# Causal mix and two FFNs on one core: VectorE's and ScalarE's orders in blocks 0 and 1 rearranged

**Profiler page.** One profiled execution on the slowest core, in us unless ns is written; L12 is line 12 of the kernel. 1 busy time (PEld: TensorE's weight loads), 2 busy tenths in 40 slices (PEclk: granted clock), 3 DMA queues, 4 the chain that ended last, 5 costly groups with the idle time before them and its releaser, 6 DMA issues.

```text
span 1340.1 us, 18247 instructions
## 1 busy us (share of the span) xinstructions
PE 1301.5 (97%) x6942; PEld 1184.4 (88%) x6942; DVE 1190.9 (89%) x1145; ACT 1010.8 (75%) x1017; POOL 2.9 (0%) x9
## 2 busy tenths in 40 slices
PE   9769999999999999999999999999999999999988
PEld 7657999999999999999999999999999999999777
DVE  8956899998989899898998989999898989987997
ACT  3447787788787788778779778778878778878975
POOL 0000000000000000000000000000000000000000
PEclk9889999999999999999999999999999999999989
DMA  9200000000000100000000000000000010000000
GB/s 278 67 30 1 0 13 31 0 12 29 12 29 0 41 0 12 29 12 29 0 14 27 12 29 12 29 0 12 29 12 29 0 41 0 12 0 13 1 0 24
DMA packets 11233, 30.89 MB, mean 23 GB/s; under 512 B 1230, under 2 KB 5582, under 8 KB 10828
## 3 DMA queue, kind: packets, MB, share of 16 engines
q1 hardware_dynamic: 11212, 30.60, 6.9%
HBM read 24.31 MB, written 6.29 MB: 23 GB/s over the span
## 4 chain that ended last, share of the span: by engine, by line
PE 89%; DVE 6%; ACT 2%; issue 2%; DMA 0%; SPq 0%; DVEq 0%; ACTq 0%
PE y L372 46%; PE h L361 41%; DVE den L722 1%; PE y L361 1%; DVE late_g L760 0%; PE y L334 0%; PE h L334 0%; DVE den L729 0%; DVE num L713 0%; ACT num L560 0%; ACT inv L575 0%; DVE den L734 0%; DMA late_g<-in_x_dram 0%; DVE num L705 0%; DVE late_g L806 0%
## 5 line engine op out<-in xcount | busy, mean ns | idle before, releaser
L372 PE MATMUL y<-wout,g 128*128 128x192 f32 x2048 | 354.1, 326 | 1.2 <-ACT g L542 1.2
L372 PEld LDWEIGHTS y<-wout,g 128*128 128x128 f32 x2048 | 338.6, 190 | 10.5 <-ACT g L542 1.6
L372 PE MATMUL y<-wout,num 128*128 128x192 f32 x1920 | 332.5, 327 | 1.7 <-DVE num L741 1.5
L372 PEld LDWEIGHTS y<-wout,num 128*128 128x128 f32 x1920 | 316.1, 190 | 2.6 <-DVE num L741 1.8
L542 ACT ACTIVATE g<-h 128x1024 f32<-128x1024 f32 x128 | 131.5, 1027 | 169.2 <-PE h L361 168.5
L705 DVE TENSOR_TENSOR num<-num,sq 128x1024 f32<-128x1024 f32 x128 | 156.6, 1223 | 79.7 <-ACT num L560 79.7
L361 PE MATMUL h<-x_a_hi,win_a_hi 128*128 128x512 f32 x504 | 177.3, 433 | 27.9 <-ACT g L542 14.2
L550 ACT ACTIVATE sq<-h 128x1024 f32<-128x1024 f32 x124 | 126.8, 1022 | 71.4 <-PE h L361 70.9
L729 DVE SCALAR_TENSOR_TENSOR den<-den,inv 128x1024 f32<-128x1024 f32 x127 | 150.1, 1220 | 32.2 <-ACT inv L580 32.2
L722 DVE SCALAR_TENSOR_TENSOR den<-sq,babs,den 128x1024 f32<-128x1024 f32 x128 | 163.7, 1279 | 1.5 <-ACT den L567 1.0
L713 DVE SCALAR_TENSOR_TENSOR num<-h,aneg,num 128x1024 f32<-128x1024 f32 x124 | 159.0, 1282 | 3.0
(11 more groups left out here) (96 smaller groups left out, 1082.5 us busy)
## 6 DMA issues: line engine op xcount, KB each, us to landing
late_g<-in_x_dram SPq DMA_DIRECT2D x14, 960.0 KB, 4.8
out_dram<-y2s SPq DMA_DIRECT2D x15, 384.0 KB, 2.3
late_g<-in_weight_gen_dram SPq DMA_DIRECT2D x1, 1568.0 KB, 11.8
wout<-in_moe_w_out_dram SPq DMA_DIRECT2D x4, 384.0 KB, 7.4
wout<-in_moe_w_out_dram SPq DMA_DIRECT2D x1, 1536.0 KB, 22.1
num<-in_moe_w_in_dram SPq DMA_DIRECT2D x4, 256.0 KB, 6.7
num<-in_moe_w_in_dram SPq DMA_DIRECT2D x8, 128.0 KB, 6.7
den<-in_moe_w_in_dram SPq DMA_DIRECT2D x1, 1024.0 KB, 14.7
```

The lines of the kernel that those rows point to most:

```text
L372: last = nc.tensor.matmul(y[:, j // 2, (j % 2) * D:(j % 2 + 1) * D], g[:, q * NT + j * P:q * NT + (j + 1) * P], wout[n][:, f, :], start=(f ...
```

**Starting point.**

| what | value |
|---|---|
| time, median of 3 runs | 1341.61 us (1341.19 to 1344.28) |
| the profiled execution: time, span | 1341.93 us, 1340.1 us |
| TensorE matmul busy | 1301.5 us, 97% |
| VectorE busy | 1190.9 us, 89% |
| ScalarE busy | 1010.8 us, 75% |
| TensorE on the chain that ended last | 89% of the span |
| mean granted clock of TensorE | 0.988 of full speed |
| TensorE busy in 160 to 1330 us | 1160.99 of 1170 us |

**Computes.**

```python
# attention-like causal mix: x (2, 4096, 192), weight_gen (2, 4096, 8 heads, 7 taps)
w = softmax(weight_gen, axis=-1)
out[b, s, h, :] = sum_k w[b, s, h, k] * x_pad[b, s + k, h, :]      # 24 columns a head

x = out.reshape(8192, 192)
# FFN1: d_ff 2048
h = x @ w_in
x = (h * sigmoid(h)) @ w_out
# FFN2: d_ff 2048, a rational gate
h = x @ w_in2
P = a[0] + a[1] * h + a[2] * h**2 + a[3] * h**3
Q = 1.0 + abs(b[0]) * abs(h) + abs(b[1]) * h**2
return (P / (Q + 1e-6)) @ w_out2
```

**Modification.** VectorE, block 0: the mix of block 1 now has lots 0 to 2, the low parts of FFN1's third weight cut, lot 3, and then the maximum and subtraction of the later taps in step 0; lots 4 and 5, the low parts of the last cut and the taps' normalisation follow in step 1. The low parts of FFN2's weights move from step 5 to step 7, where they stand behind the low parts of block 1's x. VectorE, block 1: the mix of block 2, whose lots 0 and 1 stood at the end of block 0 and the rest in step 0, now has lot 0 behind the copy of y1, lots 1 to 4 behind the low parts of FFN2's x, and lot 5 in step 1. ScalarE, block 1: Silus 1 and 2 move into step 0, Silu 1 ahead of the high parts of FFN2's x and Silu 2 behind them, both ahead of the Square, slope, Abs and reciprocal of FFN2's first step. TensorE's and the DMA queue's orders are as they were.

```diff
--- before.py
+++ after.py
@@ -623,6 +623,8 @@
                         scaled_abs(b - 2, STEPS - 1)
                     if i == 0:
                         silu(b, 0)
+                    if i == 0 and only1(b - 1):
+                        silu(b, 1)
                     if i == 0 and have(b - 1):
                         split_hi(y1, xa_hi[1], xb_hl[1], b - 1, s_t2, s_x2_hi)
                     if i % 2 == 1 and not (late(b - 1) and i == STEPS - 1):
@@ -635,7 +637,11 @@
                         split_win_hi(0, 2 + i)
                     if first and i == 5:
                         split_win_hi(1, 0)
-                    if i < STEPS - 1 and have(b):
+                    if only1(b - 1) and i == 0:
+                        silu(b, 2)
+                    elif only1(b - 1) and i == 1:
+                        pass
+                    elif i < STEPS - 1 and have(b):
                         silu(b, i + 1)
                     if first and i == 3:
                         taps_exp(2)
@@ -749,7 +755,6 @@
                 if k + 2 < K:
                     MIX.append(("mult", k + 2))
             MIX_LOTS = [0, 3, 5, 7, 9, 11, len(MIX)]
-            FIRST_LOTS = [[0, 1, 2], [3, 4, 5], [], [], [], [], [], []]
 
             def mult(b, k, dst, done):
 
@@ -860,6 +865,8 @@
                             denominator(b - 1, i - 1)
                     if i == 0 and have(b - 1):
                         drain_y1(b - 1)
+                    if i == 0 and only1(b - 1):
+                        mix(2, 0)
                     if i == 0 and have(b - 2):
                         numerator_start(b - 2, STEPS - 1)
                         numerator_end(b - 2, STEPS - 1)
@@ -867,17 +874,24 @@
                         split_lo(y1, xa_hi[1], xa_lo[1], xb_hl[1], b - 1, s_x2_hi, s_x2_lo)
                     if i == 0 and have(b - 2):
                         denominator(b - 2, STEPS - 1)
-                    if first:
-                        for lot in FIRST_LOTS[i]:
+                    if first and i == 0:
+                        for lot in (0, 1, 2):
                             mix(1, lot)
-                    elif only1(b - 1):
-                        if i == 0:
-                            for lot in range(2, len(MIX_LOTS) - 1):
-                                mix(2, lot)
-                    elif 0 < i < len(MIX_LOTS) and have(b + 1):
+                        split_win_lo(0, 2)
+                        mix(1, 3)
+                        taps_dve(2, False)
+                    elif first and i == 1:
+                        mix(1, 4)
+                        mix(1, 5)
+                        split_win_lo(0, 3)
+                        taps_dve(2, True)
+                    elif only1(b - 1) and i == 0:
+                        for lot in (1, 2, 3, 4):
+                            mix(2, lot)
+                    elif only1(b - 1) and i == 1:
+                        mix(2, 5)
+                    elif not first and not only1(b - 1) and 0 < i < len(MIX_LOTS) and have(b + 1):
                         mix(b + 1, i - 1)
-                    if first and i in (0, 1):
-                        split_win_lo(0, 2 + i)
                     if late(b - 1) and i == STEPS - 1:
                         pass
                     elif i % 2 == 1:
@@ -888,20 +902,13 @@
                     else:
                         for step in pair(b - 1, i - 2) if i > 0 else pair(b - 2, STEPS - 2):
                             divide(*step)
-                    if first and i == 2:
-                        taps_dve(2, False)
-                    if first and i == 3:
-                        taps_dve(2, True)
-                    if first and i == 5:
+                    if first and i == STEPS - 1:
                         split_win_lo(1, 0)
-                    if first and i == STEPS - 1:
                         dve.wait_ge(s_coef, 32)
                         nc.vector.tensor_scalar(aneg[:, :], aneg[:, :], -1.0, None, ALU.mult).then_inc(s_coefs, 1)
                         nc.vector.scalar_tensor_tensor(babs[:, :], babs[:, :], -1.0, babs[:, :], ALU.mult, ALU.max)\
                             .then_inc(s_coefs, 1)
                         dve.wait_ge(s_coefs, 2)
-                        mix(2, 0)
-                        mix(2, 1)
 
             def alone(b):
```

**After the run.** Faster: a run takes 1.5% less time than it did.

The changed kernel takes 1321.45 us (median of 4 runs, 1320.67 to 1322.36) against 1341.69 us (4 runs): ratio 0.9846, 95% interval 0.9828 to 0.9863, 20 us faster. The forecast was 1322.5 us.

A forecast was written before the change was run, and what follows sets the result against it. TensorE was taken to bound the kernel, busy 1301.5 of 1340.1 us. Gaps of 18.6 us plus 5 us of clock less 4.6 us of new waits give about 19 us: 1322.5 us, range 1317 to 1329 us.

The forecast's parts named there:

- two long ones: TensorE's gaps around block 1's start: 5.7 us for low parts of block 1's x nearly closes; 9.3 us for a Silu ends.
- new waits: Steps 3 to 5 of block 1: about 4 to 5 us, from block 2's mix lots and Silus 3 and 4 behind gate chains.
- the 4.6 of the forecast's sum: The amount subtracted for expected new waits in block 1 in 18.6 + 5 - 4.6, about 19 us.
- the mix of block 2 only as a cost: Block 1: four lots now stand ahead of the first numerator, counted among causes of 4 to 5 us of new waits.
- the whole gap ahead of block 1: TensorE's 5.7 us wait for the low parts of block 1's x, predicted to nearly close.
- the Silu behind the exponential: TensorE's short wait for the Silu behind the exponential, predicted to nearly close too; no separate size given.
- The idle term: TensorE's gaps before 160 us: 18.6 us won, less 4.6 us for new waits in block 1.
- The clock term: Stretches around the two long gaps: full clock gives back some 2.3 and 3.0 us, together 5.
- the two slow stretches that it named: Around the two long gaps: granted clock 0.68 and 0.64, with 7.08 and 8.20 us busy.
- The strongest way to the other side: Block 1: VectorE's and ScalarE's chain bounds FFN2's first steps, the 9.3 us wait moves to Silus 3 and 4; 1341 us.

**Why the prediction was right.**

**The main cause.** The 20 us are TensorE's waits at the handover from block 0 to block 1 (17.3 us less up to the first store of an output block), and the slow clock behind them (about 3 us less). The largest part is one place in ScalarE's order: the Silu of block 1's third step stood behind the whole gate chain of FFN2's first step, and TensorE waited 9.3 us for it. With only the Silus of its second and third step put back in the changed kernel the 9.3 us wait returned, with three smaller ones, and it took 1333.7 us instead of 1321.5; with only these Silus moved in the kernel before, that one took 1329.2 us, 12.6 us less. VectorE's part alone gave some 8 us. The two add up to the whole within the noise. How the 12.6 us divide between the two Silus was not run; in the trace before, TensorE waited 2.4 us for the first of them and 9.3 us for the second.

**Which gaps close.** The prediction named two long ones: 5.7 us for the low parts of block 1's x (the remainders that its split matmuls need), 9.3 us for the Silu. Both were closed. Of the first, the place of FFN2's weights is the larger share: with their low parts put back ahead of x's, a 4.2 us wait returned and the kernel took 1326.6 us. The taps' early place gave the rest: put back, it let VectorE idle 2.9 us for the exponential again, made block 1 start 2.7 us later, and the kernel took 1324.0 us.

**New waits.** The prediction expected 4 to 5 us of new waits in steps 3 to 5 of block 1, for Silus 3 and 4 behind gate chains with their table loads. The trace has 3.3 us for Silu 4 and 0.35 us for Silu 3, 3.7 us in all, a little under the forecast, and right in kind: gate chains and table loads stand ahead of both. Another 0.5 us each, for Silus 0 and 1, the prediction did not name, and only with them does the list of waits come to 4.6 us; that it meets the 4.6 of the forecast's sum is luck. Of the one for Silu 0 the change itself is the cause:

```profile
61.29 1.02 ACT L542 ACTIVATE g<-h 128x1024 f32<-128x1024 f32 x1 [5.74 <-DVE babs L909]
```

Its hidden values were ready at 59.3 us, but ScalarE first waits for FFN2's coefficients, which VectorE prepares behind the low parts of FFN2's weights, and these now stand later. The chain of waits of the changed kernel shows what sets the 3.3 us wait that is left (start, us, what):

```profile
74.73 0.96 DVE late_g L765
75.78 0.96 DVE num L711
...
78.24 1.16 ACT inv L575
...
83.51 1.28 ACT L542
84.81 1.02 ACT g L542
...
90.16 2.19 ACT inv L575 x2
...
94.26 1.28 ACT L542
95.55 1.03 ACT g L542
96.63 4.63 PE h L361 x10
```

Gate chain and Silu alternate on ScalarE, and each turn, from the gate's Abs to the reciprocal and from the reciprocal back to the Silu, costs a table load of 1.28 us. The Trainium skill, "ScalarE: Activation LUTs", section "What ACT_TABLE_LOAD costs", gives about 1283 ns for the load, which the trace confirms, and a drain of 1380 ns beside it, which it does not show: the load at 94.26 us follows the last pass at once, and the Silu starts 1.29 us after it.

**What the prediction left out of the mix.** It counted the mix of block 2 only as a cost, as four lots of it now stand ahead of FFN2's first numerator. They cost about nothing there: the numerator started at 75.78 us, and its slope, made by ScalarE, had come out at 74.48 + 1.20 = 75.68 us. The part that mattered is the other end of the move, the lots that no longer stand ahead of the copy of y1, FFN1's output. With the mix put back at the end of block 0 the kernel took 1325.1 us, 3.8 us more by the ratios and 3.2 us more in the trace: five passes stood ahead of the copy, and TensorE waited 2.0 us for it. In the kernel before, the same five passes had cost nothing, since VectorE idled for TensorE ahead of that copy:

```profile
69.72 0.69 DVE L696 COPY y1s<-y 128x512 f32<-128x512 f32 x1 [2.09 <-PE y L372]
```

So the mix's new place is no gain over the kernel before; it keeps the earlier start of block 1 from being lost again. The forecast, which let the whole gap ahead of block 1 count, holds only with it, and the prediction never asked what waits for the copy of y1.

**The sum.** Forecast were 14.0 us less idle time (18.6 - 4.6) and 5 us of clock, 19 us. Between block 0's first hidden step and the first store of an output block the changed kernel needs 157.6 us, and the one before needed 177.9: 20.3 us less. TensorE's listed waits there fell from 21.9 us (12.9 for Silus of FFN1 ahead of hidden steps, 5.7 for block 1's x, 2.1 for a numerator, 1.2 for the Silu behind the exponential) to 4.6 us, which is 17.3; the other 3.0 us are matmuls at a higher clock. The idle term was too small by two waits that are gone: 1.2 us, which the prediction named but gave no number, and 2.1 us for a numerator, which it did not name. The clock term was too large. Measured against the same rows of matmuls at full clock, an estimate from the traces, the two slow stretches that it named held 1.6 and 2.5 us and not 5 in all; a third, behind the 2.1 us wait, held 1.6 us and went too; and the 3.3 us wait that is left brings one of its own, 2.9 us, at 0.78 and 0.87 in two stretches of 10 us. The net is 2.8 us. The errors of the two terms went opposite ways, and so the total, 19 us forecast against 20.2 us measured by the medians, is better than its terms; that much of it is luck. The rest of the spans' difference is not put down to the change: the profiled execution of the changed kernel lost 0.9 us in the start-up, where the orders are the same (TensorE's first sixteen matmuls of block 0's mix took 3.95 us instead of 2.25), and gained 1.3 us near the end.

**The clock.** That the slow clock belongs to the gaps was argued from two stretches, and tested: with 51 matmuls that nothing reads put into the two long gaps, and every order as before, the kernel took 1338.3 us, 3.8 us less (interval 2.1 to 5.2). Rows of matmuls took 0.62 us a pair at full clock and 1.05 us behind the gaps, the higher and the lower of TensorE's two levels, 2.4 and 1.2 GHz. The Trainium skill, "TensorE: Matmul & The Clock Gate", section "What's actually happening", says that the clock is set "based on how busy the PE has been recently", and the traces agree in direction: the slow pairs follow the idle stretches. They do not follow a gap's length strictly. A wait of 2.4 us was followed by none in the kernel before and by some in the one with filled gaps; its profiled execution, the slowest of seven, gained only 1.0 us up to the first store. How much of the 20 us is clock in a median run is therefore known only to within a few microseconds.

**The strongest way to the other side**, that the wait would only move to the next Silus and cancel the gain, was real in kind and small in size: a wait of 3.3 us is left where 9.3 us were, with a slow stretch behind it.

**What to carry to other kernels.**

At a handover between stages, an engine that serves two chains should first finish what the bottleneck engine waits for now, and only then begin the new chain; look for the one short operation (here a 1 us Silu) behind a long chain (here 8 us). Where all durations are known from the trace, writing out the new order operation by operation predicts the gaps to about a microsecond, provided that every wait of the bottleneck engine in the stretch is on the list, and that for each moved operation one asks who waits for what stands behind it, in its new place and in its old one, and how long the result then lies unused: here a copy that came 4.0 us later held TensorE up by 2.0. A move that would gain nothing by itself can be what keeps another's gain. A gap costs more than its length, since TensorE's clock may be lower behind it.

**What the hardware showed that I had not expected.**

The same kernel's executions differ, and the granted clock with them. Of ten runs of the kernel before, the six with a mean clock of 0.988 took 1341.4 to 1342.6 us, and the two with 0.992 took 1339.7 and 1340.5 us; two between, at 0.989 and 0.991, took 1342.3 and 1342.2 us, so the two do not go together strictly. The slow stretch behind the 4.4 us wait near the end was shorter in the changed kernel's trace (0.83 and 1.00 against 0.75 and 0.91), with the same work in the same order; of the 20.7 us by which the spans differ, 1.2 us lies here, where the change moved nothing.
